# The mixer's causal mask: from a GpSimd select after the exponential to two 16-bit matrix products before it

### Which function is being tuned?

```python
m_new = np.maximum(f_gate[:, :, t] + m, i_gate[:, :, t])
f_stab = np.exp(f_gate[:, :, t] + m - m_new)
i_stab = np.exp(i_gate[:, :, t] - m_new)
C = f_stab[:, :, None, None] * C + i_stab[:, :, None, None] * np.einsum('bhd,bhe->bhde', vt, kt)
n = f_stab[:, :, None] * n + i_stab[:, :, None] * kt
h_tilde = np.einsum('bhde,bhe->bhd', C, qt)
nq = np.einsum('bhd,bhd->bh', n, qt)[:, :, None]
y[:, :, t] = o * h_tilde / np.maximum(np.abs(nq), 1.0)
```

### What does the change do?

The mask becomes a term of the exponents. Two constants are made once by GpSimd: the identity in bf16 and a matrix with 0 where the query's place is at or after the key's and -1e30 elsewhere. TensorE adds their product to each half of the exponents in the same accumulation; 512 columns per half, 2 halves per tile. The select on `W` and its two semaphores go, and VectorE waits for ScalarE's `W` directly.

```diff
+        ident_h = sb("ident_h", [P, P], BF16)
+        later_h = sb("later_h", [P, P], BF16)
...
+            nc.gpsimd.tensor_copy(ident_h[:], ident[:]).then_inc(mask_made, 1)
+            nc.gpsimd.memset(later_h[:], 0.0).then_inc(mask_made, 1)
+            pool.wait_ge(mask_made, 2)
+            nc.gpsimd.affine_select(out=later_h[:], in_=later_h[:], compare_op=ALU.is_ge, fill=NEG, base=0,
+                                    pattern=[[1, P]], channel_multiplier=-1).then_inc(mask_made, 1)
...
-                for par in range(2):
-                    pool.wait_ge(w_ok, g * 2 + par + 1)
-                    pool.sem_inc(pool_turn_mixer)
-                    nc.gpsimd.affine_select(out=W[u][:, par], in_=W[u][:, par], compare_op=ALU.is_ge, fill=0.0, base=0,
-                                            pattern=[[0, NP], [1, P]], channel_multiplier=-1).then_inc(masked_ok, 1)
...
-                    dve.wait_ge(masked_ok, g * 2 + par + 1)
+                    dve.wait_ge(w_ok, g * 2 + par + 1)
...
-                    nc.tensor.matmul(pE[par], exp_l[half][rows, at], exp_r[half][rows, :, at],
-                                     start=True, stop=True).then_inc(e_pe, 1)
+                    nc.tensor.matmul(pE[par], exp_l[half][rows, at], exp_r[half][rows, :, at], start=True, stop=False)
+                if g < 1:
+                    pe.wait_ge(mask_made, 3)
+                for par in range(2):
+                    nc.tensor.matmul(pE[par], ident_h[:], later_h[:, :].unsqueeze(1).broadcast_to([P, NP, P]),
+                                     start=False, stop=True).then_inc(e_pe, 1)
```

More of the change, by code:

```diff
@@ L146, in build @@
         w_ok = sem("w_ok")
-        masked_ok = sem("masked_ok")
-        pool_turn_mixer = sem("pool_turn_mixer")
+        mask_made = sem("mask_made")
         exp_zero = sem("exp_zero")
```

### What does the profiler show before the change?

The page is one execution under the profiler, slowest core; times in us unless marked ns, Lnnn a source line. Parts: engine busy times, 40 slices in busy tenths (PEclk is TensorE's granted clock), DMA queues, the critical chain, the costliest instruction groups (busy, mean ns, idle before and its releaser), DMA issues.

```text
span 792.4 us, 18425 instructions
## 1 busy us (share of the span) xinstructions
PE 761.1 (96%) x6783; PEld 699.6 (88%) x6783; DVE 523.2 (66%) x1430; ACT 470.1 (59%) x1010; POOL 393.7 (50%) x468
## 2 busy tenths in 40 slices
PE   9899999999999999999999999999999999999995
PEld 8777777778789898999999899989999999999894
DVE  8679898778687678647765866586577656441431
ACT  7466665324277628763884588277728853892673
POOL 7456656544227525660655176336525660773233
PEclk9899999999999999999999999999999999999998
DMA  9999999144103121211221122202121111221000
GB/s 126 174 196 192 181 174 177 60 127 125 56 26 89 51 72 43 65 55 51 62 61 62 35 67 65 73 26 64 51 72 50 57 59 48 72 58 36 1 1 25
DMA packets 137777, 61.17 MB, mean 77 GB/s; under 512 B 104472, under 2 KB 135960, under 8 KB 137688
## 3 DMA queue, kind: packets, MB, share of 16 engines
q1 hardware_dynamic: 113368, 48.66, 26.5%
q0 software_dynamic: 2464, 7.89, 3.1%
q10 hardware_dynamic: 21856, 3.45, 3.0%
HBM read 51.67 MB, written 8.26 MB: 76 GB/s over the span
## 4 chain that ended last, share of the span: by engine, by line
PE 66%; ACT 6%; DVE 4%; issue 2%; POOL 1%; DMA 1%; ACTq 0%; SPq 0%; POOLq 0%
PE bank L1968 7%; PE bank L2063 7%; PE bank L1969 7%; PE bank L1975 7%; PE bank L2065 6%; PE bank L2064 6%; PE bank L1977 3%; PE bank L1976 3%; PE bank L2021 3%; PE bank L2023 3%; PE bank L2022 3%; PE bank L1901 2%; PE bank L2009 2%; PE bank L2006 1%; ACT unit L1821 1%
## 5 line engine op out<-in xcount | busy, mean ns | idle before, releaser
L1360 POOL TENSOR_TENSOR gl_lo<-unit,gl_hi 128x384 fp32r<-128x384 f32 x128 | 130.4, 1019 | 267.3 <-ACT gl_hi L1837 267.2
L2063 PE MATMUL bank<-Wo_hi,gl_hi 128*128 128x320 f32 x384 | 124.7, 325 | 0.6 <-POOL gl_lo L1360 0.6
L2065 PE MATMUL bank<-Wo_hi,gl_lo 128*128 128x320 f32 x384 | 118.6, 309 | 0.0
L2064 PE MATMUL bank<-Wo_lo,gl_hi 128*128 128x320 f32 x384 | 118.4, 308 | 0.0
L1801 ACT ACTIVATE hid_hi<-bank 128x384 fp32r<-128x384 f32 x64 | 31.4, 491 | 129.7 <-PE bank L1977 129.7
L1635 DVE SCALAR_TENSOR_TENSOR unit<-bank,unit 128x384 f32<-128x384 f32 x104 | 57.8, 556 | 73.7 <-ACT bank L1830 73.7
L1818 ACT ACTIVATE unit<-bank 128x384 f32<-128x384 f32 x128 | 62.2, 486 | 49.2 <-PE bank L1977 39.9
L1968 PE MATMUL bank<-x_hi,Wi_hi 128*128 128x384 f32 x224 | 80.2, 358 | 2.4 <-DVE unit L1638 1.6
L1969 PE MATMUL bank<-x_hi,Wi_lo 128*128 128x384 f32 x224 | 75.7, 338 | 0.0
L2063 PEld LDWEIGHTS bank<-Wo_hi,gl_hi 128*128 128x128 f32 x384 | 72.5, 189 | 3.1 <-POOL gl_lo L1360 3.1
L1638 DVE TENSOR_TENSOR unit<-unit,bank 128x384 f32<-128x384 f32 x128 | 70.9, 554 | 4.4
(11 more groups left out here) (303 smaller groups left out, 2044.7 us busy)
## 6 DMA issues: line engine op xcount, KB each, us to landing
stage<-in_moe_w_dram SPq DMA_DIRECT2D x32, 320.0 KB, 2.9
stage<-in_moe_w_dram SPq DMA_DIRECT2D x32, 256.0 KB, 2.6
stage<-in_moe_w_dram SPq DMA_DIRECT2D x96, 64.0 KB, 2.4
k_in<-in_k_dram SPq DMA_DIRECT2D x24, 160.0 KB, 4.4
q_in<-in_q_dram SPq DMA_DIRECT2D x24, 160.0 KB, 4.7
v_in<-in_v_dram SPq DMA_DIRECT2D x24, 160.0 KB, 4.1
x_rows<-xt SPq DMA_DIRECT2D x24, 160.0 KB, 3.6
o_in<-in_o_gate_dram ACTq DMA_DIRECT2D x21, 160.0 KB, 4.3
```

The lines of the kernel that those rows point to most:

```text
L1360: nc.gpsimd.tensor_tensor(gl_lo[:, b, :], ex[:, b, :], gl_hi[:, b, :].bitcast(F32), ALU.subtract).then_inc(gl_ok, 1)
L2063: nc.tensor.matmul(acc[j][:, 0:DM], gl_hi[:, f % RG, t_], Wo_hi[:, f, :], start=(f == 0), stop=False)
L2064: nc.tensor.matmul(acc[j][:, 0:DM], gl_hi[:, f % RG, t_], Wo_lo[:, f, :], start=False, stop=False)
L2065: return nc.tensor.matmul(acc[j][:, 0:DM], gl_lo[:, f % RG, t_], Wo_hi[:, f, :], start=False, stop=(f == NF2 - 1))
```

### What were the times without the change?

| | |
|---|---|
| time, median of 3 runs | 794.65 us (794.06 to 795.2) |
| time of the profiled execution | 794.11 us |
| its span | 792.4 us |
| PE (TensorE products) busy | 761.1 us, 96% |
| DVE (VectorE) busy | 523.2 us, 66% |
| ACT (ScalarE) busy | 470.1 us, 59% |
| POOL (GpSimd) busy | 393.7 us, 50% |
| mean granted TensorE clock | 0.991 |
| first and last start of the mask | 14.1 and 142.3 us |

### Faster or slower?

About level: a run takes 0.17% more time than it did.

Measured side by side, the changed kernel took 796.74 us (median of 17 runs, 795.21 to 797.74) and the kernel before 795.31 us (17 runs, 793.09 to 797.01). The ratio is 1.0017, with a 95% interval of 1.0010 to 1.0024: the change costs about 1.4 us, and more than nothing. The forecast of 799 us had the direction right and made the change three times too large (+4.4 us on the 794.65 us that it started from).

What follows compares the result with a forecast made beforehand. TensorE was taken to set the pace in 12 mixer tiles (+6 us) and VectorE in the 12 others (about -1 us); the start gives back perhaps 0.5 us. In all +4.5 us: 799 us, range 795.3 to 803.5.

Steps and rivals of the forecast that it cites:

- A product costs about 0.25 us, 0.5 us a tile, whole where TensorE sets the pace.: Mixer, 12 tiles where TensorE transposes xt without a wait: two 512-column 16-bit products land whole, +6 us.
- Where TensorE waits for xt, the wait takes the products and VectorE's relief gives a little back.: Mixer, the 12 other tiles: 0.5 of 0.58 us idle takes the products, VectorE up to 0.48 us earlier; about -1 us.
- The start gives back perhaps 0.5 us.: Mixer's start, where the first tile's select ran beside VectorE's row work: perhaps 0.5 us given back.
- The strongest way to the other side: Mixer: without selects each of 24 tiles gains 0.1 to 0.2 us; 791.5 us; chance of faster by over 0.2%: 0.12.

### Why was the prediction right in direction and wrong in size?

The main cause of the measured outcome: the two products lengthen TensorE's queue, which sets the pace of most tiles. From the fifth tile to the end of the mixer TensorE took 120.3 us instead of 115.9, 4.4 us more. Of that only about 1.4 us (ratio 1.0017) reached the end, because TensorE idled less ahead of the fourth tile (0.87 us instead of 2.76) and did not spend that tile at its lower clock (5.20 us instead of 7.63). Over the runs the mean granted clock rose from 0.9930 to 0.9954. By my estimate 0.0024 of 794 us is 1.9 us of work at full speed; a line through the 88 runs of the kernel before, 0.4 us for each 0.001 of the clock, would make it 1.0 us. Runs of equal mean clock differ by more than the medians do: at 0.994 four changed ones (median 796.9 us) against 31 before (794.7), at 0.995 five (797.5) against eight (793.2).

- "A product costs about 0.25 us, 0.5 us a tile, whole where TensorE sets the pace." Right. The 16-bit products were issued 0.23 us apart (a pair from 33.13 to 33.58 us). Tiles that TensorE had set before went from 4.59 to 4.99 us and from 5.67 to 6.21 us. The forecast was 12 tiles and 6 us; from the fifth to the 23rd tile, 12 became longer, by 5.6 us together. The Trainium skill, on the page "TensorE: Matmul & The Clock Gate", section "Wait — 56ns, not 53.3ns?", gives 215.7 ns from start to start for 512 columns at the full clock. The trace agrees within 5%: 0.45 us for the pair.
- (`xt` are the finished rows that VectorE makes and TensorE transposes.) "Where TensorE waits for xt, the wait takes the products and VectorE's relief gives a little back." Right. The wait for `xt` fell from 7.0 us in 12 tiles to 3.5 us in 6, and the tiles with VectorE's routing work went from about 5.44 to 5.17 us; seven tiles became shorter, by 1.8 us together, where I had said about 1 us. With neither select nor products the steady stretch was 0.9 us shorter than before. `xt` took 0.49 us where it had taken 0.97 beside the select, though only 3 of 24 had been that long. The Trainium skill, page "SBUF — State Buffer", section "Who interferes with whom", says that a VectorE instruction with two SBUF inputs contends with a GpSimd instruction that reads SBUF, over a port pair that they share and that it calls an exclusive lock. These two durations fit that.
- "The start gives back perhaps 0.5 us." This is the step that failed: it left out a wait and its effect on the clock, both put at nothing. I spread the products evenly over 24 tiles and took the start for a matter of GpSimd and VectorE. But the fourth tile has to wait for the second half of the exponents from memory, and the row of the exponents' product showed it: 2.8 us of idle time. The first three tiles' products (1.1 us) fell into that wait and cost nothing.
- Behind the wait the clock fell, which I had not looked for at all. The fourth tile took 7.63 us before, most of it at 1.2 GHz (granted 0.58 from 28 to 36 us), and 5.20 us after at 1.00, with two more products in it. That is 2.4 us, the larger part of the error. The effect of such a wait was shown by itself in a lighter kernel. With the loads of v and of the output gates cut to one head of eight, and nothing changed but seven dummy products in the 2.0 us wait, the fourth tile went from 6.33 to 4.79 us and the kernel from 792.29 to 790.23 us (part of this 2.1 us is a second fall of the clock that went away too, in the first expert's routing). Against that kernel, at the same clock (median of the runs 0.997 for both), the changed one with the same loads was 3.9 us slower (794.10; 4.5 us by the ratios to the kernel before, 0.9995 against 0.9939, as the two were measured in different rounds). This is nearly the 4.5 us I had forecast, and about twice what the change seemed to cost when the clock was not held equal (792.29 against 794.10).
- The strongest way to the other side (VectorE sets the pace in most tiles and TensorE's products hide in idle time, 791.5 us) did not happen: only the tiles with routing work gained.

What stays open. In the kernel with all its loads the part of the clock was not isolated. Filling the wait there made the fourth tile 4.79 us long in the profile, but the mean clock reached 0.996 in only four of 12 runs, and neither these (794.12 to 795.49 us) nor the kernel as a whole (796.28 us) got faster. In the profile the filler ran about 1 us too long, and ScalarE then waited 7.5 us instead of 2.4 for the weight pieces, with 1.8 us of idle TensorE behind it; that these ate the gain is argued, not shown. Doing the change in the first three tiles alone gave 796.88 us, slower than before. Its one profile shows a 2.6 us stall behind a late weight piece and a slow stretch of the clock after it, but whether every run had one is not known, and two of its three runs with a clock of 0.995 were slow too (796.53 and 797.45 us). Each kernel has one profile, so parts of the difference between the two may be chance: the exponents landed at 28.4 us before and at 27.5 us after, and between 27.2 and 28.9 us in other kernels with a wait of this kind (29.3 in the one without any mask).

### What carries over to other kernels?

Before pricing work that is added to TensorE's queue, find every wait of TensorE on a transfer and its granted clock behind it: work ahead of such a wait is free (1.1 us here), and may even pay for work elsewhere by keeping the clock up, as seven dummy products did in the lighter kernel. Compare kernels at equal mean clock when they differ by less than a per cent; a change that seems cheap may be an expensive one with filler in it. And before filling such a wait, or speeding up the start, look at what the later tiles wait for: in the kernel with all its loads the filler was followed by longer waits for weight pieces, and nothing was won.

### What was not expected of the hardware?

- The clock fell behind idle times of TensorE that are short for such a price: 2.76 us cost the fourth tile about 2.8 us (7.63 against 4.79 with the wait filled), 2.00 us cost it 1.5 us (6.33 against 4.79). After 0.87 and 1.07 us of idle at that place it stayed at full speed. The length of the idle time alone does not settle it: in the first expert's routing the clock fell behind 1.19 us of idle in the light kernel before, and stayed up behind 1.16 us with seven dummy products and behind 1.53 us in the kernel without any mask.
- It fell once in the changed kernel as well, behind the mixer. The row before it has an idle time of 1.06 us, and 31 products of 384 columns then took 6.91 us, against 5.65 us in the kernel before:

```profile
179.03 0.31 PE L1948 MATMUL bank<-ids_at,spot 128*128 128x6 f16 x6 [1.06 <-DVE spot L1591]
...
181.94 6.91 PE L1906 MATMUL bank<-Wi_hi 128*128 128x384 f32 x31
```

- A product of 128 columns with 32-bit operands appears twice in the records and takes 0.24 us (16 of them: 32 records, 3.84 us), about as long as one of 512 columns in 16 bits (0.23 us).
- Time won ahead of the experts did not all stay won: the light kernel with seven dummy products came to the first expert 5.1 us before its changed counterpart (184.79 against 189.90 us) and ended 4.0 us before it by their spans (788.4 against 792.4 us). In the first expert's routing it waited for VectorE, 1.16 us at 199 us.
